# Token weights summed and split by GpSimd during the late MLP, kept in device memory, and loaded ready for a seven-product mixing

**Trace summary.** One profiled execution on the slowest core, in us unless ns is written; L12 is line 12 of the kernel. 1 busy time (PEld: TensorE's weight loads), 2 busy tenths in 40 slices (PEclk: granted clock), 3 DMA queues, 4 the chain that ended last, 5 costly groups with the idle time before them and its releaser, 6 DMA issues.

```text
span 534.0 us, 8748 instructions
## 1 busy us (share of the span) xinstructions
PE 515.1 (96%) x3258; PEld 470.3 (88%) x3258; DVE 300.7 (56%) x723; ACT 192.8 (36%) x503; POOL 206.0 (39%) x220
## 2 busy tenths in 40 slices
PE   9999999999999999999999999999988797799997
PEld 7889889988998899988999988888978687799997
DVE  7756647565465432222133222456799999777452
ACT  6645345443454121100121012665553164244020
POOL 6896001010010104980004200324989799389000
PEclk9999999999999999999999999999999899699999
DMA  7863223221210000432000200000104326120122
GB/s 221 278 226 85 93 80 135 84 88 44 68 44 21 1 0 1 142 99 75 0 1 31 88 0 1 0 2 0 45 15 145 122 65 187 32 72 2 45 103 90
DMA packets 26075, 37.84 MB, mean 71 GB/s; under 512 B 2736, under 2 KB 18864, under 8 KB 26032
## 3 DMA queue, kind: packets, MB, share of 16 engines
q1 hardware_dynamic: 26032, 37.27, 22.2%
HBM read 34.12 MB, written 3.15 MB: 70 GB/s over the span
## 4 chain that ended last, share of the span: by engine, by line
PE 83%; POOL 8%; DVE 6%; issue 2%; ACT 1%; DMA 0%; DVEq 0%; POOLq 0%; ACTq 0%
PE bank L1012 13%; PE bank L1031 13%; PE bank L1238 13%; PE bank L1256 12%; PE bank L1829 8%; PE bank L1851 6%; PE bank L1627 5%; POOL ring_l L1487 4%; PE bank L632 4%; PE bank L572 3%; PE bank L595 3%; POOL bias L443 1%; POOL w_t L1478 1%; DVE z_s L1591 1%; POOL w_t L1475 1%
## 5 line engine op out<-in xcount | busy, mean ns | idle before, releaser
L1829 PE MATMUL bank<-ring_h,z_hi 128*128 128x384 f32 x168 | 59.5, 354 | 12.8 <-issue 6.4
L1012 PE MATMUL bank<-xnT,w1h 128*128 128x256 f32 x368 | 69.6, 289 | 0.0
L1238 PE MATMUL bank<-xnT,w1h 128*128 128x384 f32 x256 | 65.2, 335 | 0.0
L1012 PEld LDWEIGHTS bank<-xnT,w1h 128*128 128x128 f32 x368 | 57.3, 191 | 2.2 <-issue 1.7
L1467 POOL TENSOR_TENSOR z<-x,z 128x512 f32<-128x512 f32 x24 | 33.1, 1401 | 64.6 <-ACT z L1542 64.6
L1829 PE MATMUL bank<-ring_h,z_lo 128*128 128x384 f32 x168 | 57.9, 345 | 0.0
L1829 PE MATMUL bank<-ring_l,z_hi 128*128 128x384 f32 x168 | 57.9, 345 | 0.0
L1012 PE MATMUL bank<-xnT,w1l 128*128 128x256 f32 x184 | 51.9, 282 | 0.0
L907 POOL TENSOR_SCALAR rtmp<-mean_var 128x2 f32<-128x2 f32 x6 | 1.6, 270 | 129.8 <-DVE mean_var L879 129.8
L1219 ACT ACTIVATE hTh<-bank 128x384 fp32r<-128x384 f32 x32 | 15.6, 491 | 97.6 <-PE bank L1238 97.6
L525 ACT ACTIVATE sp_buf<-sp_buf,row_max 128x232 f32<-128x232 f32 (+1 forms) x96 | 44.3, 465 | 7.5 <-DVE row_max L469 7.5
(11 more groups left out here) (164 smaller groups left out, 1210.7 us busy)
## 6 DMA issues: line engine op xcount, KB each, us to landing
raw<-w SPq DMA_DIRECT2D x7, 1024.0 KB, 6.4
v_sb<-vwin SPq DMA_DIRECT2D x16, 256.0 KB, 2.8
raw<-wtokT SPq DMA_DIRECT2D x18, 192.0 KB, 2.6
raw_tok<-wtokT SPq DMA_DIRECT2D x18, 192.0 KB, 2.5
w_t<-wtokT SPq DMA_DIRECT2D x18, 192.0 KB, 3.1
q_sb<-qT SPq DMA_DIRECT2D x24, 128.0 KB, 3.4
outT<-out_sb SPq DMA_DIRECT2D x16, 192.0 KB, 1.9
k_sb<-kcols SPq DMA_DIRECT2D x16, 184.0 KB, 3.6
```

The lines of the kernel that those rows point to most:

```text
L1012: last = nc.tensor.matmul(bank_of(n)[:, 0:AN], wt[q][:, d, f * P:(f + 1) * P], xnT[:, AT * c:AT * c + AT, low, d, :], start=d == 0 and m = ...
L1238: last = nc.tensor.matmul(h_bank[f % 2][:, 0:CN], wt[slot][:, d, fs], tokens(low, d), start=first, stop=(d == DC - 1 and wt is w1l))
L1829: last = nc.tensor.matmul(bank, z_slot(zt, j)[:, ds], wt[j % RING][:, :], start=(n in STARTS and s == 0 and m == 0), stop=(s == TILES - 1 ...
```

**Starting point.**

- runs: 534.67, 536.27, 537.61 us, median 536.27
- profiled execution: 535.83 us, of it 534.0 in the span of the profile
- PE busy: 515.1 us (96%)
- PE weight loads: 470.3 us (88%)
- DVE, ACT, POOL busy: 300.7, 192.8, 206.0 us
- mixing matmuls (384 columns), mean in the records, by operand pair: 354, 345, 345 ns, 168 of each
- mean granted clock of PE: 0.987 of full speed
- moved by DMA: 37.84 MB
- HBM read, written: 34.12 MB, 3.15 MB

**Reference program.**

```python
def _moe_ref(x, g_ln, w_ch1, w_ch2):
    ...
    ch = np.maximum(xn @ w_ch1, 0.0) @ w_ch2
    return (x + ch).astype(np.float32)

def _moe2_ref(x, w_theta, w_tok_r, w_tok_i, w_ch):
    theta = x @ w_theta
    cos_t, sin_t = (np.cos(theta), np.sin(theta))
    zr = x * cos_t
    zi = x * sin_t
    yr = np.einsum('ts,bsd->btd', w_tok_r, zr)
    yi = np.einsum('ts,bsd->btd', w_tok_i, zi)
    y = yr + yi
    u = x + y
    return (u + np.maximum(u @ w_ch, 0.0)).astype(np.float32)
```

**Modification.** POOL computes, for each of the six tiles of 128 rows of the token weights, the four block sums (t2, t1, t3, n4) and the high and low halves of the four sums and of three blocks as they are, 14 pieces of 384 columns for each row. It does so between and behind the weight splits of the last quarters (`split_tok`, called from `mlp_pool`). SP loads the blocks (`load_tok_raw`) and stores the halves to a tensor `tok_parts` in device memory (`store_tok`), 1.5 MB for the sums and 1.1 MB for the raw blocks of a tile. In the mixing a step's pair (high and low, 384 KB) is loaded into a ring of eight slots. Along with that:

- `tok_difference`, `tok_sums`, `tok_high_part`, `tok_low` and the splits of the token weights are gone from the mixing, on DVE, POOL and ACT.
- ACT makes `wth`, behind the first `h_high` of the last quarter, and POOL only `wtl`, behind all six `split_tok`.
- DVE makes `wcl`, between the additions of P3 and P4, and `u_lows(1)` stands behind the addition of P4.
- DVE's sums and ACT's highs for P6 begin one round of rotation later; P1's addition stands ahead of the sum of the last tile.
- DVE's first `frac` waits until all stores have landed, since its buffers lie where `tok_in` was; the tile buffers of `split_tok` lie where attention's were, so its loads wait for the end of the early part (`turn_out` at TURNS).

```diff
+        def load_tok_raw(sp, s):
+            rows = slice(s * P, (s + 1) * P)
+            dst, done = tok_in[s % 2], tok_arrived[s % 2]
+            if s >= 2:
+                sp.wait_ge(tok_done[0], s - 1)
+            sp.dma_start(dst[:, 0:2, :], wtokT[:, rows, 0:CN].rearrange("r p n -> p r n")).then_inc(done, 16)
+            sp.dma_start(dst[:, 2, :], wtokT[1, rows, CN:]).then_inc(done, 16)
+            sp.dma_start(dst[:, 3, :], wtokT[0, rows, CN:]).then_inc(done, 16)
+
+        def store_tok(sp, s):
+            for part in (1, 0):
+                sp.wait_ge(tok_done[part], s + 1)
+                slots = slice(TOK_RAWS, TOK_RAWS + TOK_SUMS) if part else slice(0, TOK_RAWS)
+                sp.dma_start(tok_parts[s, :, slots, :, :], tok_out[part][:, :, :, :].bitcast(F32)).then_inc(tok_stored[part], 16)
+
+        def split_tok(pool, s):
+            b11, b21, b22, b12 = (tok_in[s % 2][:, i, :] for i in range(4))
+            t2, t1, t3, n4 = (tok_sums[:, i, :] for i in range(4))
+            pool.wait_ge(tok_arrived[s % 2], 48 * (s // 2 + 1))
+            if s >= 1:
+                pool.wait_ge(tok_done[1], s)
+            nc.gpsimd.tensor_tensor(t1, b12, b11, ALU.subtract).then_inc(tok_step, 1)
+            nc.gpsimd.tensor_tensor(t3, b22, b12, ALU.subtract).then_inc(tok_step, 1)
+            pool.wait_ge(tok_step, 4 * s + 1)
+            nc.gpsimd.tensor_tensor(t2, b22, t1, ALU.subtract).then_inc(tok_step, 1)
+            pool.wait_ge(tok_step, 4 * s + 3)
+            nc.gpsimd.tensor_tensor(n4, b21, t2, ALU.subtract).then_inc(tok_step, 1)
+            pool.wait_ge(tok_step, 4 * s + 4)
+            for part, raws in ((1, tok_sums[:, :, :]), (0, tok_in[s % 2][:, 0:TOK_RAWS, :])):
+                if s >= 1:
+                    pool.wait_ge(tok_stored[part], 16 * s)
+                high = tok_out[part][:, :, 0, :]
+                nc.gpsimd.tensor_scalar(high, raws, 1.0, 0.0, ALU.mult, ALU.add).then_inc(tok_high, 1)
+                pool.wait_ge(tok_high, 2 * s + 2 - part)
+                nc.gpsimd.tensor_tensor(tok_out[part][:, :, 1, :], raws, high.bitcast(F32), ALU.subtract).then_inc(tok_done[part], 1)
...
         def mlp_sync(sp):
-            for j in range(6, 2 * QUARTERS):
-                load_raw(sp, j)
+            load_raw(sp, 6)
+            sp.wait_ge(turn_out, TURNS)
+            load_tok_raw(sp, 0)
+            load_tok_raw(sp, 1)
+            load_raw(sp, 7)
+            for s in range(TILES):
+                store_tok(sp, s)
+                if s + 2 < TILES:
+                    load_tok_raw(sp, s + 2)
+                if s == 1:
+                    load_theta(sp)
+                if s == 2:
+                    load_ch(sp)
...
                 split_raw(pool, j)
+                if j >= 5:
+                    split_tok(pool, j - 5)
+            for s in range(3, TILES):
+                split_tok(pool, s)
...
-        RING = TILES
+        RING = 8
...
+            def load_tok(j):
+                n, s = divmod(j, TILES)
+                if j == 0:
+                    sp.wait_ge(ch_mm, CT * CHUNKS * LATE)
+                    for part in range(2):
+                        sp.wait_ge(tok_stored[part], 16 * TILES)
+                if j == 3:
+                    sp.wait_ge(ch_mm, CT * CHUNKS * LATES)
+                if j >= RING:
+                    wait_used(sp, j - RING)
+                sp.dma_start(ring[j % RING][:, :, :].bitcast(F32), tok_parts[s, :, TOK_SLOT[n], :, :]).then_inc(tok_loaded[j % RING], 16)
...
             pool.wait_ge(ch_mm, CT * CHUNKS * LATE)
-            pool.wait_ge(theta_scaled, 1)
-            split(wth[:, :, :], wtl[:, :, :], raw_theta, theta_split)
-            split_tok(0)
-            split_tok(1)
-            for t in range(TILES):
+            pool.wait_ge(theta_high, 1)
+            nc.gpsimd.tensor_tensor(wtl[:, :, :], raw_theta, wth[:, :, :].bitcast(F32), ALU.subtract).then_inc(theta_split, 1)
+            for t in range(TT):
                 rotate(t)
...
                 dve.wait_ge(theta_mm, m + 1)
+                if m == 0:
+                    for part in range(2):
+                        dve.wait_ge(tok_stored[part], 16 * TILES)
...
-                    pe.wait_ge(tok_split, j + 1)
+                    pe.wait_ge(tok_loaded[j % RING], 16 * (j // RING + 1))
```

More of the change, by code:

```diff
@@ new lines, in program @@
+        tok_arrived = [sem(f"tok_arrived{s}") for s in range(2)]
+        tok_step, tok_high = sem("tok_step"), sem("tok_high")
+        tok_done, tok_stored = [sem(f"tok_done{part}") for part in range(2)], [sem(f"tok_stored{part}") for part in range(2)]
+        def load_tok_raw(sp, s):
[6 more added lines that the diff above has]
+            sp.dma_start(dst[:, 3, :], wtokT[0, rows, CN:]).then_inc(done, 16)
@@ L1295, in program @@
         wcl = placed("wcl", 140, [P, DC, DM], F32R)
[L1296 to L1300, removed]
+        ring_places = (24, 27, 156, 112, 115, 118, 121, 108)
+        ring = [placed(f"ring{s}", kb, [P, 2, CN], F32R) for s, kb in enumerate(ring_places)]
         out_sb = placed("out_sb", 160.5, [P, 2, CN])
@@ L1334, in last_added @@
             return max(n for n in range(PRODUCTS) if ADDED_TO[n] == CHANNELS[k])
[L1336 to L1344, removed]
+        TOK_SLOT = {P1: 0, P2: 1, P3: 2, P6: 3, P5: 4, P7: 5, P4: 6}
         x2T_second = placed("x2T_second", 30, [P, DC, P])
@@ L1407, in mixing_sync @@
         def mixing_sync(sp):
[L1408 to L1436, removed]
+            def load_tok(j):
[9 more added lines that the diff above has]
+                sp.dma_start(ring[j % RING][:, :, :].bitcast(F32), tok_parts[s, :, TOK_SLOT[n], :, :]).then_inc(tok_loaded[j % RING], 16)
+            for j in range(STEPS):
+                load_tok(j)
             for n, (b, th) in enumerate(CHANNELS):
@@ L1645, in last_quarter_scalar @@
             c0 = LATE * CHUNKS * FC
-            for c in range(HALVES):
-                h_high(act, c0 + c * FC)
+            h_high(act, c0)
+            act.wait_ge(ch_mm, CT * CHUNKS * LATE)
+            act.wait_ge(theta_scaled, 1)
+            nc.scalar.activation(wth[:, :, :], raw_theta, ACT.Copy).then_inc(theta_high, 1)
+            h_high(act, c0 + FC)
             h_high(act, c0 + 2 * FC)
@@ L1776, in mixing_vector @@
                         sum_low_part(dve, P6 * TILES + s - 1)
+            add_product(P1)
+            sums(dve, TILES - 1)
+            sum_low_part(dve, P6 * TILES + TILES - 2)
             sum_low_part(dve, P6 * TILES + TILES - 1)
-            for s in range(2):
-                tok_difference(s)
-            add_product(P1)
-            for s in range(2, TILES):
-                tok_difference(s)
             for s in range(TILES):
@@ L1827, in product @@
                             pe.wait_ge(y_added, (n - 2) * DC + d + 1)
-                        for m, (zt, wt) in enumerate(((z_hi, ring_h), (z_hi, ring_l), (z_lo, ring_h))):
-                            last = nc.tensor.matmul(bank, z_slot(zt, j)[:, ds], wt[j % RING][:, :],
+                        for m, (zt, low) in enumerate(((z_hi, 0), (z_hi, 1), (z_lo, 0))):
+                            last = nc.tensor.matmul(bank, z_slot(zt, j)[:, ds], ring[j % RING][:, low, :],
                                                     start=(n in STARTS and s == 0 and m == 0),
```

110 lines of the change are left out of this document (24 added, 86 removed).

**Outcome.** The edit saved 3.7% of the run time.

| | before | after |
|---|---|---|
| median | 535.5 us (4 runs, 534.67 to 537.61) | 515.79 us (4 runs, 515.63 to 516.02) |
| ratio | | 0.9627, 95% interval 0.9595 to 0.9658 |
| profiled execution, its span | 535.83, 534.0 | 516.02, 514.2 |
| mean granted clock of PE | 0.987 | 0.999 |
| POOL, DVE, ACT busy | 206.0, 300.7, 192.8 us | 192.1, 262.4, 181.4 us |

What follows compares the result with a forecast made beforehand. TensorE, busy 515.1 of 534.0 us, was taken as the bound. 535.8 - 14.2 (waits) - 1.1 (wait count) - 4.5 (clock) + 0.7 (waits left) = 516.7, with 0.4 for the median 517.1; range 515.0 to 526.5.

Steps and rivals of the forecast that it cites:

- The waits (14.2 + 1.1 - 0.7): Mixing: PE's listed waits of 14.2 us go, plus 1.1 of uncounted wait, with 0.7 left over.
- the two DVE waits: Mixing, before 420 us: PE's waits on DVE of 1.5 and 0.8 us shrink, 0.7 of 2.3 left.
- The clock (4.5): Mixing: PE's lower clock behind long waits goes, 2.9 us on the last 216 matmuls and 1.6 from 420 to 440.
- the wait count (1.1): Mixing: each of seven PE waits is really 0.16 us longer than listed, 1.1 in all.
- the 6.4 us of issue: P7's start: PE waits for a low half of z, DVE being held up by POOL; goes with POOL silent.
- the ring_l waits (4.8 and 0.7): Mixing: PE's waits for ring tiles that POOL makes, three of 4.8 us together and a single 0.7, go.
- The tightest place on DVE: P5's start: DVE finishes P2's addition and one low half at 426.4, with 0.6 us to spare.
- The added work: Late MLP: POOL's tiles take 13.3 us each, ending at 319, wtl at 323.5, with 7 us to spare.
- The late-weights rival: Tiles of 15 us put wtl at 334: PE stands 4 to 6 us, clock 2 to 4; 523 to 527, chance 0.16.
- the rival: Stores under 220 GB/s delay DVE's first frac; at 180 GB/s 22 us late, result 542, chance 0.04.
- Ring loads: Mixing: 42 loads of 0.39 MB, 187 GB/s, issued seven steps ahead by SP, cost PE nothing.
- The port, read widely: Late MLP: POOL's long subtractions lock out every DVE instruction, holding h_low; up to 30 us, result 547, chance 0.01.

Runs made afterwards that it cites:

- sums_early: The changed kernel with DVE's and ACT's sums for P6 begun a round of rotation earlier, as before the change: 516.57 us, ratio 0.9645.
- ring2: The changed kernel with two ring slots in place of eight: 539.94 us.
- late2: The changed kernel with two more subtractions of 1536 columns on POOL ahead of wtl, 7.1 us of work: 515.93 us.
- late4: The changed kernel with four more subtractions of 1536 columns on POOL ahead of wtl, 14.2 us of work: 524.49 us.
- pool_copy: The changed kernel with 80 idle one-input copies of 384 columns on POOL behind its last rotation: 518.66 us.
- store_twice: The changed kernel with every store of token pieces made a second time to another tensor, all waits on both: 527.38 us.

**Why the prediction was right.**

**The time.** 517.1 was forecast, 515.8 measured, inside 515.0 to 526.5; of the 1.3 us between them 0.6 is no mechanism, since the forecast added 0.4 from the profiled execution to the median, where the changed kernel's median lies 0.2 below its profiled one. The change of 19.7 us in the medians stands against 19.2 forecast (19.8 between the profiled executions against 19.1).

**The waits (14.2 + 1.1 - 0.7).** Right: all five rows are gone but for 0.5. The 0.7 left over was 0.47. By `sums_early`, 1.2 of the 1.8 us that the two DVE waits lost did not need the later start of the sums.

**The clock (4.5) and the wait count (1.1).** Together slightly too small. The forecast of the profiled execution with 0.5 in place of 0.7 comes to 516.5, and 516.0 was profiled, so another 0.5 went. The chain that ended last shows the whole second part of the mixing in one piece (start us, us, what):

```profile
402.71 75.14 PE bank L1788 x432
477.86 33.30 PE bank L1810 x192
```

432 matmuls in 75.14 us are 37.6 for 216, against the 40.41 of the earlier trace rows for the last 216 before; I had 37.5 for them. So this part of the clock term was right to 0.1. The wait count is the likelier place: it took 0.16 us for each of seven waits, and `ring2` shows 0.29 (0.17 to the modelled end, 0.12 for the matmul behind the wait), so by an estimate from it 2.0 and not 1.1. No run tests this alone.

**What held what.** The text said that DVE suffers beside POOL and that the 6.4 us of issue is the same story, but counted the ring_l waits (4.8 and 0.7) to POOL's own pace. That step was incomplete. Alone, two of POOL's instructions are 2.0 us and would keep up with PE's 2.1. The trace before has the longest of these waits, 3.8 us, behind DVE, and then POOL slower beside DVE (1.46 and 1.45 us):

```profile
419.28 2.20 POOL L1475 TENSOR_TENSOR w_t<-w_t,w_t 128x384 f32<-128x384 f32 x2 [3.02 <-DVE w_t L1742]
...
428.12 1.46 POOL L1475 TENSOR_TENSOR w_t<-w_t,w_t 128x384 f32<-128x384 f32 x1
429.54 1.45 POOL L1487 TENSOR_TENSOR ring_l<-w_t,ring_h 128x384 fp32r<-128x384 f32 x1
```

POOL stood 3.02 us for a difference of weights that DVE made late, behind its sums and lows of 0.7 to 1.8 us. DVE began P1's addition at 419.58 there, so it alone would have held PE too, but less long than the ring tile did. With POOL's results not wanted at all, waits of 3.1, 6.4 and 2.7 us come back, at other places in part. So the port is enough for a loss of nearly the size of the gain, and about 2 us are left for the token weights being ready and for DVE's six differences. Had the change left POOL busy in the mixing with two-input instructions on SBUF, it would have won little; with memsets it would have lost nothing.

**The tightest place on DVE.** The prediction had P5 wait for P2's addition with 0.6 us to spare. P5's lows began at 424.16, and the first was there at 424.8, 2.9 us before P5 began (144 matmuls of 0.174 behind 402.71 are 427.8). PE was 0.7 later than forecast, and DVE 1.6 sooner, since additions of 128 columns come every 0.2 us, not 0.28, and the sums every 0.6, not 0.7.

**The added work.** The straight lines between 384 and 2048 elements gave tile lengths within 2% (13.07 against 13.3), and wtl at 322.4 against 323.5. The stated 7 us to spare were 8.3, and `late2` and `late4` put the edge between 7.1 and 14.2 of extra work, with a loss of 8.7 behind it. The late-weights rival had 4 to 6 us of standing for a wtl at 334, and 7.3 for one at 337.8 fits that; its 2 to 4 of lower clock were too many, with about 1.4.

**DMA.** The rate was taken 27% too low (305 against 416 GB/s with the engines full), which only made the rival look nearer than it is. The prediction's estimate of 5.6 us for the large store stands beside 5.1 measured. The formula that it quoted from the Trainium skill, "DMA: Bandwidth & Descriptors", section Anatomy of one DMA, is fitted there to DMAs that GpSimd issues, and these are issued by SP, so the nearness is no test of it. Ring loads are hidden, as said, and the eight slots were not needed for that.

**The port, read widely.** Chance 0.01: h_low's 557 ns mean in the changed kernel, beside 97 us of POOL work, shows it didn't come. The rule's narrow form agrees with all three kinds of idle work.

**What to carry to other kernels.**

Work on an engine that nobody waits for is not free: ask what POOL reads at the time at which DVE has two SBUF inputs to read, and put POOL's work where DVE works from PSUM. If halves of constants are wanted in several orders, making them in a quiet stretch and passing them through device memory can cost nothing but DMA time that nobody used. And a list of waits names who came last; whether the one named was the cause needs a look at what that one waited for itself, and a run in which it does the same work for nobody.

**What the runs showed of the hardware.**

- POOL's two-input instruction of 384 columns lengthened DVE's 512-column sums from 0.68 to 1.49 us, its copy to 0.99, its memset not at all (0.68).
- A store of 1.5 MB to HBM in 12 KB runs landed in 5.1 us; with stores doubled, 416 GB/s passed at a full DMA share.
- POOL's instructions of 384 columns grew as well beside DVE: two-input ones from 1.01 to 1.28 us on the mean, copies from 0.51 to 0.72.
- In the mixing, PE's granted clock was lower in the stretches of 13 to 20 us with single waits of 3.1 us and more (0.82 to 0.91 on the mean). It was 1.00 around a single wait of 2.1 (`pool_copy`) and through 28 waits of up to 0.8 (`ring2`). The length of one wait does not say it all: in the first 25 us of `store_twice` the grant was 0.87, and the longest wait there was 1.4.
